# Relayed semaphore counts taken out of an attention and two-layer MLP kernel

### What does this kernel compute?

```python
q_pool = q.reshape(B, H, S // 2, 2, D).mean(axis=3)
scores = scale * np.matmul(q_pool, k.transpose(0, 1, 3, 2))
attn = softmax(scores)
x = merge_heads(np.matmul(attn, v)).reshape(1152, 512)
h = x @ w_in                                       # 512 -> 2048
g = np.maximum(h, 0.0) + np.log1p(np.exp(-np.abs(h)))
x = g @ w_out                                      # 2048 -> 512
rms = np.sqrt(np.mean(x * x, axis=-1, keepdims=True) + 1e-06)
xn = x / rms * rms_g
gate, val = xn @ w_gate, xn @ w_val                # 512 -> 1536
out = (gate / (1.0 + np.exp(-gate)) * val) @ w_out
```

### What does the change do?

Counts raised by a separate `sem_inc` after a wait are gone. Where TensorE, SyncE or ScalarE waited for such a count, it now waits for the count that the instruction itself raises: the maximum (`s_free` is `p_max`), the low parts of q, v and the weights, the gate times the reciprocal of rms, the value, the squares and the root. `also()` gives a second reader of the same semaphore with its own count. Initial credits of weight loads and of scores are replaced by not waiting the first time. The diff:

```diff
--- before.py
+++ after.py
@@ -168,30 +168,37 @@
         q_in, k_in, v_in = ([ch(f"{x}_in{par}") for par in range(2)] for x in "qkv")
         raw_free = ch("raw_free")
         kq_ready, kq_free = ch("kq_ready"), ch("kq_free")
+        q_done = kq_ready.also()
         v_ready, v_free = ch("v_ready"), ch("v_free")
-        s_full, s_free = ch("s_full"), ch("s_free")
+        v_done = v_ready.also()
+        s_full = ch("s_full")
         p_max, p_exp = ch("p_max"), ch("p_exp")
+        s_free = p_max.also()
         t_full, t_hi, t_free = ch("t_full"), ch("t_hi"), ch("t_free")
         pv_full, side_ok, fold_ok = ch("pv_full"), ch("side_ok"), ch("fold_ok")
         inv_raw, inv_ok, inv_full = ch("inv_raw"), ch("inv_ok"), ch("inv_full")
         x_raw, x_hi_ok, x_done = ch("x_raw"), ch("x_hi_ok"), ch("x_done")
         wraw_in = [ch(f"wraw_in{s}") for s in range(WR)]
-        wraw_free, whi_ok = ch("wraw_free"), ch("whi_ok")
+        whi_ok = ch("whi_ok")
         w_ready, w_free = ch("w_ready"), ch("w_free")
+        wraw_free = w_ready.also()
         h_full = ch("h_full")
         g_raw, g_hi, g_full = ch("g_raw"), ch("g_hi"), ch("g_full")
         g_done, log_free = g_raw.also(), g_full.also()
-        y_full, y_free = ch("y_full"), ch("y_free")
+        y_full = ch("y_full")
         y_ready, sq_ready, y_done = ch("y_ready"), ch("sq_ready"), ch("y_done")
+        y_free = sq_ready.also()
         yx_full, sqsum_ok = ch("yx_full"), ch("sqsum_ok")
-        rms_full, rms_free, rms_ok = ch("rms_full"), ch("rms_free"), ch("rms_ok")
-        gate_full, gate_free = ch("gate_full"), ch("gate_free")
+        rms_full, rms_ok = ch("rms_full"), ch("rms_ok")
+        rms_free = rms_ok.also()
+        gate_full = ch("gate_full")
         val_full, val_free = ch("val_full"), ch("val_free")
         gs_ready, silu_ok = ch("gs_ready"), ch("silu_ok")
+        gate_free, val_done = gs_ready.also(), val_free.also()
         z_raw, z_hi, z_full = ch("z_raw"), ch("z_hi"), ch("z_full")
         o_full, o_sb, o_free = ch("o_full"), ch("o_sb"), ch("o_free")
         stored = ch("stored")
-        pool_self, act_self, dve_self = ch("pool_self"), ch("act_self"), ch("dve_self")
+        pool_self, dve_self = ch("pool_self"), ch("dve_self")
 
         blk = ctx.enter_context(nc.Block())
 
@@ -210,17 +217,17 @@
                 sp.dma_start(v_raw[:, par, :, :].rearrange("p j d -> p (j d)"),
                              v[g * P:(g + 1) * P, :]).then_inc(v_in[par].sem, 16)
 
-            def load_weight(n, s):
-                sp.wait_ge(wraw_free.sem, wraw_free.more())
+            def load_weight(n, s, first=False):
+                if not first:
+                    sp.wait_ge(wraw_free.sem, wraw_free.more())
                 sp.dma_start(w_raw[:, s, :], w_stream[n * P:(n + 1) * P, :]).then_inc(wraw_in[s].sem, 16)
 
             sp.sem_inc(raw_free.sem, 2)
-            sp.sem_inc(wraw_free.sem, WR)
             for b in range(B):
                 load_head(b, 0, 0)
                 load_head(b, 1, 1)
                 for n in range(WR):
-                    load_weight(n, n)
+                    load_weight(n, n, first=b == 0)
                 for i in range(1, H // 2):
                     load_head(b, i * 2, 0)
                     load_head(b, i * 2 + 1, 1)
@@ -236,14 +243,18 @@
             def hi(dst, src):
                 return g.tensor_scalar(dst, src, 1.0, 1.0, ALU.mult, ALU.mult)
 
-            def split_q(par, dst, src):
+            def split_q(par, dst, src, last=True):
                 g.tensor_tensor(q_sum[:, src], q_raw[:, par, 0, src], q_raw[:, par, 1, src], ALU.add).then_inc(pool_self.sem, 1)
                 pool.wait_ge(pool_self.sem, pool_self.more())
                 hi(qt_hi[:, par, dst], q_sum[:, src]).then_inc(pool_self.sem, 1)
                 pool.wait_ge(pool_self.sem, pool_self.more())
-                g.tensor_tensor(qt_lo[:, par, dst], q_sum[:, src], qt_hi[:, par, dst].bitcast(F32),
-                                       ALU.subtract).then_inc(pool_self.sem, 1)
-                pool.wait_ge(pool_self.sem, pool_self.more())
+                low = g.tensor_tensor(qt_lo[:, par, dst], q_sum[:, src], qt_hi[:, par, dst].bitcast(F32), ALU.subtract)
+                if last:
+                    low.then_inc(kq_ready.sem, 1)
+                    pool.wait_ge(q_done.sem, q_done.more())
+                else:
+                    low.then_inc(pool_self.sem, 1)
+                    pool.wait_ge(pool_self.sem, pool_self.more())
 
             def split_k(par):
                 pool.wait_ge(kq_free.sem, kq_free.more())
@@ -261,37 +272,27 @@
                 hi(vv[:, par, :, 0:D], v_raw[:, par, :, :]).then_inc(pool_self.sem, 1)
                 pool.wait_ge(pool_self.sem, pool_self.more())
                 g.tensor_tensor(vv[:, par, :, D:2 * D], v_raw[:, par, :, :],
-                                       vv[:, par, :, 0:D].bitcast(F32), ALU.subtract).then_inc(pool_self.sem, 1)
-                pool.wait_ge(pool_self.sem, pool_self.more())
-                pool.sem_inc(v_ready.sem, 1)
+                                       vv[:, par, :, 0:D].bitcast(F32), ALU.subtract).then_inc(v_ready.sem, 1)
+                pool.wait_ge(v_done.sem, v_done.more())
 
             def split_pair():
 
                 split_k(0)
                 for t0, t1 in ((0, 1), (1, 2), (2, FULL)):
-                    split_q(0, slice(t0 * P, t1 * P), slice(t0 * P, t1 * P))
-                    if t1 < FULL:
-                        pool.sem_inc(kq_ready.sem, 1)
-
+                    split_q(0, slice(t0 * P, t1 * P), slice(t0 * P, t1 * P), last=t1 < FULL)
                 split_q(0, slice(FULL * P, Q), slice(FULL * P, Q))
-                pool.sem_inc(kq_ready.sem, 1)
                 split_k(1)
                 split_q(1, slice(QW - TAIL, QW), slice(FULL * P, Q))
-                pool.sem_inc(kq_ready.sem, 1)
                 split_v(0)
                 for t0, t1 in ((0, 1), (1, FULL)):
                     split_q(1, slice(t0 * P, t1 * P), slice(t0 * P, t1 * P))
-                    pool.sem_inc(kq_ready.sem, 1)
                 pool.sem_inc(raw_free.sem, 1)
                 split_v(1)
                 pool.sem_inc(raw_free.sem, 1)
 
             def weight_lo(s):
                 pool.wait_ge(whi_ok.sem, whi_ok.more())
-                g.tensor_tensor(w_lo[:, s, :], w_raw[:, s, :], w_hi[:, s, :].bitcast(F32), ALU.subtract).then_inc(pool_self.sem, 1)
-                pool.wait_ge(pool_self.sem, pool_self.more())
-                pool.sem_inc(w_ready.sem, 1)
-                pool.sem_inc(wraw_free.sem, 1)
+                g.tensor_tensor(w_lo[:, s, :], w_raw[:, s, :], w_hi[:, s, :].bitcast(F32), ALU.subtract).then_inc(w_ready.sem, 1)
 
             pool.wait_ge(const_pool.sem, const_pool.more())
             pool.sem_inc(kq_free.sem, 2)
@@ -320,7 +321,6 @@
 
             def exponent(k):
                 act.wait_ge(p_max.sem, p_max.more())
-                act.sem_inc(s_free.sem, 1)
                 a.activation(p_tile(k), p_tile(k), ACT.Exp, bias=neg_max[:, k:k + 1], scale=-1.0,
                              accum_out=row_sum[:, k:k + 1]).then_inc(p_exp.sem, 1)
 
@@ -398,10 +398,7 @@
                     act.wait_ge(y_full.sem, y_full.more())
                     act.wait_ge(y_done.sem, y_done.more())
                     a.activation(halves(y_raw), pair(f), ACT.Copy, scale=gain[:, f:f + 1]).then_inc(y_ready.sem, 1)
-                    a.activation(halves(y_sq), pair(f), ACT.Square).then_inc(act_self.sem, 1)
-                    act.wait_ge(act_self.sem, act_self.more())
-                    act.sem_inc(sq_ready.sem, 1)
-                    act.sem_inc(y_free.sem, 1)
+                    a.activation(halves(y_sq), pair(f), ACT.Square).then_inc(sq_ready.sem, 1)
                     weight_hi(WR - 1)
 
                 down1(0, first=True)
@@ -417,16 +414,12 @@
                         z_high(m - 1, s + 1)
                         weight_hi(2 * (1 - s) + 1)
                     act.wait_ge(gs_ready.sem, gs_ready.more())
-                    act.sem_inc(gate_free.sem, 1)
                     a.activation(gate_b[s], gate_b[s], ACT.Silu).then_inc(silu_ok.sem, 1)
                     weight_hi(2 * s)
 
                 a.preload_act_table_set("sqrt_and_others")
                 act.wait_ge(rms_full.sem, rms_full.more())
-                a.activation(halves(rms), pair(3), ACT.Sqrt, scale=1.0 / E, bias=eps[:, 0:1]).then_inc(act_self.sem, 1)
-                act.wait_ge(act_self.sem, act_self.more())
-                act.sem_inc(rms_ok.sem, 1)
-                act.sem_inc(rms_free.sem, 1)
+                a.activation(halves(rms), pair(3), ACT.Sqrt, scale=1.0 / E, bias=eps[:, 0:1]).then_inc(rms_ok.sem, 1)
                 a.preload_act_table_set("silu_and_others")
                 up2(0, 0, first=True)
                 up2(1, 1)
@@ -583,9 +576,8 @@
                     if not first:
                         z_low(m - 1, s + 1)
```

(12 more changed lines are left out.)

### What does the profiler show before the change?

The page is one execution under the profiler, slowest core; times in us unless marked ns, Lnnn a source line. Parts: engine busy times, 40 slices in busy tenths (PEclk is TensorE's granted clock), DMA queues, the critical chain, the costliest instruction groups (busy, mean ns, idle before and its releaser), DMA issues.

```text
span 713.3 us, 12882 instructions
## 1 busy us (share of the span) xinstructions
PE 691.3 (97%) x5068; PEld 676.3 (95%) x5068; DVE 389.7 (55%) x569; ACT 372.1 (52%) x619; POOL 354.4 (50%) x372
## 2 busy tenths in 40 slices
PE   6989999999999999999999989999999999999998
PEld 6888999899999999999988989988999999999997
DVE  1889898744411274551079999995543023654401
ACT  1977888745532344433158868875654234434420
POOL 5787776034444444344687677740444342544441
PEclk9999999999999999999999999999999999999999
DMA  8337241113223223222917426020223322322221
GB/s 228 75 94 166 49 119 31 31 33 101 76 88 91 75 75 89 76 87 91 238 69 166 111 56 165 3 60 1 81 83 90 86 76 61 104 78 87 78 73 66
DMA packets 28508, 62.51 MB, mean 88 GB/s; under 512 B 3744, under 2 KB 3872, under 8 KB 28448
## 3 DMA queue, kind: packets, MB, share of 16 engines
q1 hardware_dynamic: 27008, 59.26, 30.4%
q10 hardware_dynamic: 1440, 2.43, 0.9%
HBM read 59.31 MB, written 2.36 MB: 86 GB/s over the span
## 4 chain that ended last, share of the span: by engine, by line
PE 84%; DVE 7%; POOL 3%; ACT 2%; DMA 1%; issue 1%; SPq 0%; POOLq 0%; DVEq 0%; ACTq 0%
PE ps L712 20%; PE ps L710 20%; PE ps L709 20%; PE ps L651 8%; PE ps L638 6%; PE ps L628 5%; PE ps L629 5%; DVE prob L458 3%; DVE big_lo L465 2%; DMA k_raw<-in_kT 1%; POOL kt L254 1%; DVE xt_lo L499 1%; ACT big_hi L319 1%; PE ps L661 1%; ACT prob L324 1%
## 5 line engine op out<-in xcount | busy, mean ns | idle before, releaser
L291 POOL TENSOR_TENSOR w_lo<-w_raw,w_hi 128x512 fp32r<-128x512 f32 x136 | 180.2, 1325 | 281.5 <-ACT w_hi L313 277.4
L709 PE MATMUL ps<-xt_hi,w_hi 128*128 128x288 f32 x640 | 178.5, 294 | 0.0
L710 PE MATMUL ps<-xt_lo,w_hi 128*128 128x288 f32 x640 | 178.0, 294 | 0.0
L712 PE MATMUL ps<-xt_hi,w_lo 128*128 128x288 f32 x640 | 137.0, 295 | 0.0
L313 ACT CAST w_hi<-w_raw 128x512 fp32r<-128x512 f32 x136 | 83.5, 614 | 84.9 <-PE ps L712 80.4
L710 PE MATMUL ps<-big_lo,w_hi 128*128 128x288 f32 x448 | 124.5, 294 | 0.0
L709 PE MATMUL ps<-big_hi,w_hi 128*128 128x288 f32 x448 | 124.3, 292 | 0.0
L709 PEld LDWEIGHTS ps<-xt_hi,w_hi 128*128 128x128 f32 x640 | 120.2, 188 | 0.2
L710 PEld LDWEIGHTS ps<-xt_lo,w_hi 128*128 128x128 f32 x640 | 120.2, 188 | 0.1
L458 DVE TENSOR_SCALAR_CACHE_REDUCE prob<-ps 128x1152 f32<-128x1152 f32 x72 | 97.5, 1355 | 30.9 <-PE ps L629 28.0
L324 ACT ACTIVATE prob<-prob,neg_max 128x1152 f32<-128x1152 f32 x72 | 91.0, 1263 | 28.2 <-DVE prob L458 28.0
(11 more groups left out here) (64 smaller groups left out, 906.4 us busy)
## 6 DMA issues: line engine op xcount, KB each, us to landing
w_raw<-in_w_stream SPq DMA_DIRECT2D x136, 256.0 KB, 2.6
k_raw<-in_kT SPq DMA_DIRECT2D x32, 288.0 KB, 5.1
q_raw<-in_qT SPq DMA_DIRECT2D x32, 288.0 KB, 6.5
v_raw<-in_v SPq DMA_DIRECT2D x16, 288.0 KB, 7.6
out_x<-prob ACTq DMA_DIRECT2D x8, 288.0 KB, 2.1
ident<-in_eye ACTq DMA_DIRECT2D x1, 64.0 KB, 1.8
gain<-in_rms_g ACTq DMA_DIRECT2D x1, 2.0 KB, 3.9
```

The lines of the kernel that those rows point to most:

```text
L291: g.tensor_tensor(w_lo[:, s, :], w_raw[:, s, :], w_hi[:, s, :].bitcast(F32), ALU.subtract).then_inc(pool_self.sem, 1)
L709: mm(dst[:, half], wh, x_h[:, half], start=start, stop=False)
L710: mm(dst[:, half], wh, x_l[:, half], start=False, stop=False)
L712: done = mm(dst[:, half], wl, x_h[:, half], start=False, stop=stop)
```

### How fast was the old version?

| | |
|---|---|
| time, median of 3 runs | 712.87 us |
| the profiled execution, its own time | 715.09 us |
| span of its trace | 713.3 us |
| TensorE matmuls busy | 691.3 us (97%) |
| VectorE busy | 389.7 us (55%) |
| ScalarE busy | 372.1 us (52%) |
| GpSimd busy | 354.4 us (50%) |
| share of the chain that ended last | PE 84%, DVE 7%, POOL 3%, ACT 2%, DMA 1%, issue 1% |
| matmuls busy from 0 to 127 us (attention of the first batch) | 122.78 us |
| matmuls busy from 127 to 360 us (its MLPs) | 232.30 us |
| matmuls busy from 360 to 485 us (attention of the second batch) | 118.65 us |

### What did the forecast say?

TensorE was taken to set the time, its matmuls busy 97% of the span. GpSimd's chain at 0.8 us plus 1.2 us of other attention stalls gave 2.0 us off 712.87, so 711.0 us, range 709.5 to 712.6.

### What happened to the run time?

The kernel now needs 0.66% less time.

| | before | changed |
|---|---|---|
| median of 5 runs | 712.98 us (712.7 to 714.29) | 708.74 us (706.83 to 709.73) |
| ratio, 95% interval | | 0.9934 (0.9914 to 0.9954) |
| the profiled execution, its own time | 715.09 us | 706.83 us |
| span of its trace | 713.3 us | 704.9 us |

The account below looks back on a forecast made before the run.

Parts of the forecast that it names:

- Nothing from the weights' counts: Both MLP stages: no TensorE idle time before matmuls (0.7 us in the first's 233 us), so direct weights' counts bring nothing.
- The attention's counts: Two attention stages: all the gain lies there, 0.8 us from GpSimd's chain plus 1.2 us outside it, 2.0 us together.
- GpSimd's chain at the start: From 6 to 39 us, GpSimd splitting k, q, v for two head pairs: eight places, about 0.1 us each, 0.8 us shorter.
- The scores' wait for the maximum: Attention scores wait through ScalarE: 0.20 us relay against 0.08 us plain hop; open and hidden stalls together 1.2 us.
- open stall: Outside GpSimd's part: 5 to 8 open at 0.12 us each, besides about ten hidden at 0.05 to 0.1 us.
- The way to the slower side that was named: Two more VectorE tiny sums take 2.1 us, not 0.4, delaying maxima: adds 3.4 us, 714.3 us; chance of slower 0.05.
- Nothing from the squares, the gate and the value: Both MLP stages: no idle time before TensorE's matmuls, so direct counts for gate, value and squares bring nothing.

### Why was the prediction wrong?

The direction was right and the size was not: 2.0 us less were forecast, 711.0 us with 709.5 as the lower end of the range, and 4.2 us less came (708.74 us; in a second series 5.8 us less). The step that failed is the one that put the weights' counts at nothing; alone they brought 1.6 us.

- **Nothing from the weights' counts: wrong, and the largest miss.** The step was that TensorE shows no idle time for weights, so their direct counts bring nothing. That looked only at who waits for the count. With the weights' counts alone made direct the kernel took 711.70 us against 713.29, ratio 0.9976 (0.9961 to 0.9991), 1.6 us less, and in its trace the MLP stages, where nearly all weights are used, moved by 0.01 us. What moved in both batches alike were the last head pairs, by 0.88 and 0.91 us. There GpSimd makes four low parts of weights. Without waiting for itself (0.26 us each) it ends sooner. VectorE's low part of x (x less its high part), which touches only SBUF and stood behind GpSimd, then takes 0.57 to 0.67 us instead of 1.54 and 1.57.
- **The main cause of the gain beyond the forecast** is this: where a VectorE operation with operands in SBUF alone finds a GpSimd operation running, it ends only after it, and the change moved these meetings. In the changed kernel the last pair of each batch gained 0.96 and 1.01 us there, some 2 us of the total. With the attention's counts alone made direct these two places gained 0.05 and 0.13 us. With every relay left in, and VectorE's low part of x moved behind its next operation in all pairs, they gained 1.06 and 1.09 us. The step is thus shown apart from the hops.
- **The attention's counts: 2.0 us forecast, 2.7 us measured, but only in part for the reason given.** All attention counts together, with weights as before, gave 710.45 us against 713.12, ratio 0.9960 (0.9946 to 0.9974), so between 1.9 and 3.9 us less: 2.0 lies within this. With the 1.6 us of the weights it adds up to the 4.2 us. But the hops that can be seen, in the next two points, make about 1.2 us. The rest comes from meetings elsewhere that got shorter and longer. These I read from traces only, and what each is worth in the medians stays open. That the forecast for this part came so near was in part luck.
- **GpSimd's chain at the start: right in size, by fewer places.** Forecast 0.8 us from eight hops of 0.1. From its first operation on k to the end of its last low part of q for the first pair GpSimd took 22.41 us before and 21.66 in the changed kernel, 0.75 less. Six of the eight places lie there: four gaps became 0.10 us shorter, and two, where a second wait follows, about 0.17.
- **The scores' wait for the maximum: over-sized.** Forecast 0.12 us for each open stall, since a plain hop was taken as 0.08 us from GpSimd's rows. VectorE to TensorE directly took 0.16 us where the relay took 0.20, and in the first pair of the second batch five maxima gained 0.19 us together. In later pairs TensorE mostly wasn't waiting for it, and the steps there are 0.00 to 0.07 us. Of the 1.2 us forecast, about 0.2 us per batch can be seen.
- **The way to the slower side that was named: real, but outweighed.** It was that VectorE's tiny sums (a constant added to a few row sums) take 2.1 us instead of 0.4 and hold up the next maximum. Some did get longer (from 0.16 us to 0.95 to 1.08), and cost 0.8 to 0.9 us each at two or three places; others got shorter. The same mechanism was put down as a risk alone, while at the low part of x before's own trace showed 0.49 to 2.87 us for equal work, so that more could be won than lost.
- **Nothing from the squares, the gate and the value: right for the time, but the MLPs weren't still.** The direct squares' count let ScalarE cast the next weight 0.3 us sooner; GpSimd then began 0.08 us ahead of VectorE's add, which took 1.85 us instead of 0.75, and TensorE paused, 0.4 us per batch lost. In three of four second MLPs of the changed kernel the matmuls behind the pause ran 1.3% closer together, which won 1.4 us each: the MLP stages gave 2.0 us in one trace and 0.6 in the other. It isn't shown that this made the change faster: with the squares' relay put back pause and closer spacing were gone and the kernel took 707.89 us, between the changed kernel's own 708.74 and 707.45.

The Trainium skill, SBUF — State Buffer, section "SBUF: two separate sides", says that a VectorE operation with two SBUF inputs and a GpSimd operation that reads SBUF exclude each other for a whole instruction. The traces agree: the low part of x took 0.57 us against 1.54, 2.62 and 2.87, ended each time about 0.35 us after GpSimd, while the operation that reads PSUM took 1.41 us whatever GpSimd did.

### What carries over to other kernels?

A count that no one is seen to wait for can still be worth removing, or harmful, through when the engine that raises it next works. Before a change that shifts GpSimd, list VectorE's operations with SBUF operands only on the path, and look at the spread of their durations for equal work (here 0.49 to 2.87 us): that spread, not the hop of 0.1 us, is the size of what can come or go. Where it is wide, put such an operation where GpSimd is idle, and check all meetings: the move that won 1.1 us in one pair lost 1.4 in another.

### What did the runs show of the hardware?

- **How long a held VectorE operation takes.** Where a VectorE operation with its operands in SBUF found GpSimd operations running, it ended a fixed time after the last of them, in all nine traces, and that time was its own unhindered duration less 0.13 to 0.15 us: 0.33 to 0.36 us for the low part of x with 320 columns (0.49 alone), 0.27 to 0.29 us with 256 columns (0.42 alone), 0.62 us for the add of squares with 576 columns (0.75 alone), 0.02 to 0.03 us for the tiny sum of 4 or 5 columns (0.16 alone). It looks as if it did almost all of its work after GpSimd's end; a tiny one was held as long as a large one (2.12 us, in before's trace).
- **The other way round.** In before's trace GpSimd's low part of a weight at 248.25 us began 0.22 us after VectorE's last add of squares. The add took its usual 0.75 us, and GpSimd's operation 1.68 us; in the changed kernel's trace GpSimd began first and took 1.31, and the add 1.85.
- **Two spacings of the same matmuls.** Back-to-back matmuls of 288 columns, each with its own weight load, stood 131.67 ns apart in almost every stretch, at full granted clock. In three stretches of the changed kernel (both second MLPs of one trace, the first of the other) they stood 130.0 ns apart throughout, 1.4 us less over some 830 matmuls. All three followed a pause ahead of the sum of squares, and the matmuls ahead of the pause stood at 131.67; but three equal pauses (one in the changed kernel, two in the kernel before with the squares' count alone made direct) and two longer ones (in the kernel before with a VectorE copy added there) were followed by 131.67. What picks the spacing stays open.
- **The clock after idle time.** In before's trace TensorE was busy for 1.94 of 4.00 us up to 412.0, and the granted clock then stood at 0.5, which is 1.2 GHz of 2.4, for 3.4 us. Between its maxima at 412.5 and 420.0 us the eight other traces, none with a fall there, gained 1.0 to 1.2 us on it. A like fall at 12.6 us, with TensorE busy for 2.20 of 4.60 us up to it, cost 1.0 us at the second maximum and at most 0.1 us by the third, since TensorE had to wait for GpSimd there.
